# Spreading the eight transposes of a token tile between the matmuls of a later tile, in the last stage of a fused attention and feed-forward kernel

### What does this kernel compute?

```python
x = masked_attention(q, k, v, proj)            # 2 x 8 heads, 768 positions of 64 -> 1536 tokens x 512
for e in range(4):                             # four experts, weighted by p
    out += p[:, e:e+1] * (relu(x @ w1[e]) @ w2[e])
# the last stage, 12 tiles of 128 tokens:
h = out @ w_in                                 # 512 -> 1024
ex = np.exp(h - max(h)); solu = h * ex / (sum(ex) + 1e-9)
ln = (solu - mean(solu)) / np.sqrt(var(solu) + 1e-6) * g_ln
return ln @ w_out                              # 1024 -> 512
```

### What does the change do?

In the nine steps the eight transposes of tile t are no longer issued as a block ahead of the hidden columns of tile t+3. Two of them go between the three matmuls of each of the four blocks of the first hidden half. The waits, the operands and the number of instructions are otherwise the same; the waits for tile t+3 now come ahead of the transposes of tile t, and the wait for tile t's norm stands behind the first matmul. Tiles 9 to 11 use `turn_rows` as before.

```diff
+            def turn_block(t, r, f):
+                return pe.transpose(bank[:, turned_bank(t) + f // 4, (f % 4) * P:(f % 4 + 1) * P],
+                                    z_of(t, r)[:, f * P:(f + 1) * P], ident[:])
+
+            def rows_ready(t):
+                pe.wait_ge(n_done, t + 1)
+                if turned_bank(t) == NT0:
+                    pe.wait_ge(nt_lo_done, 2 * t + 1)
...
+            def turn_and_hide(t, r, ahead, r_ahead):
+                pe.wait_ge(x2_split, ahead + 1)
+                pe.wait_ge(z_done, ahead - 1)
+                for d in range(DB):
+                    hi, lo = (w[0][:].rearrange("p (f k) -> p f k", f=FB // 2)[:, :, d * P:(d + 1) * P] for w in (w_hi, w_lo))
+                    pe.matmul(bank[:, 2 * r_ahead, :], x2_hi[r_ahead][:, d, :], hi, start=(d == 0), stop=False)
+                    if d == 0:
+                        rows_ready(t)
+                    turn_block(t, r, 2 * d)
+                    pe.matmul(bank[:, 2 * r_ahead, :], x2_hi[r_ahead][:, d, :], lo, start=False, stop=False)
+                    mm = turn_block(t, r, 2 * d + 1)
+                    if d == DB - 1:
+                        mm.then_inc(nt_full, 1)
+                    pe.matmul(bank[:, 2 * r_ahead, :], x2_lo[r_ahead][:, d, :], hi, start=False, stop=(d == DB - 1))
+                hidden_half(ahead, r_ahead, 1).then_inc(u_full, 1)
...
             def step(t, r):
-                turn_rows(t, r)
-                hidden(t + 3, 1 - r)
+                turn_and_hide(t, r, t + 3, 1 - r)
                 project(t, r)
```

More of the change, by code:

```diff
@@ L1087, in _, with hidden_block, turn_rows @@
                             down(n, e, f - 2)
+            def hidden_block(t, r, c, d):
+                hi, lo = (w[c][:].rearrange("p (f k) -> p f k", f=FB // 2)[:, :, d * P:(d + 1) * P] for w in (w_hi, w_lo))
+                pe.matmul(bank[:, 2 * r + c, :], x2_hi[r][:, d, :], hi, start=(d == 0), stop=False)
+                pe.matmul(bank[:, 2 * r + c, :], x2_hi[r][:, d, :], lo, start=False, stop=False)
+                return pe.matmul(bank[:, 2 * r + c, :], x2_lo[r][:, d, :], hi, start=False, stop=(d == DB - 1))
             def hidden_half(t, r, c):
                 for d in range(DB):
[L1092 to L1095, removed]
-                return mm
+                    mm = hidden_block(t, r, c, d)
+                return mm
+            def turn_block(t, r, f):
[5 more added lines that the diff above has]
+                    pe.wait_ge(nt_lo_done, 2 * t + 1)
+            def turn_rows(t, r):
+                rows_ready(t)
+                for f in range(FB):
+                    mm = turn_block(t, r, f)
+                mm.then_inc(nt_full, 1)
             def hidden(t, r):
```

### What did one profiled run look like?

How to read it: one execution, slowest core, us unless ns; L and a number is a source line. 1 busy time by engine, 2 the same in 40 slices (tenths; PEclk the granted TensorE clock), 3 DMA queues, 4 the chain that set the end, 5 groups by cost and what they waited for, 6 DMA issues and landing times.

```text
span 906.6 us, 12938 instructions
## 1 busy us (share of the span) xinstructions
PE 887.6 (98%) x4416; PEld 762.9 (84%) x4416; DVE 375.9 (41%) x731; ACT 283.1 (31%) x585; POOL 371.0 (41%) x371
## 2 busy tenths in 40 slices
PE   4999999999999999999999999999999999999998
PEld 3999999999888888888888888888888888788886
DVE  4988898889412121212121211212121213755563
ACT  3888888888311111111010101011111111223222
POOL 4487655663572046602066401167220397411110
PEclk9999999999999999999999999999999999999999
DMA  8666668753340002100012100012100021000001
GB/s 242 170 186 165 186 182 214 196 131 90 91 186 0 0 23 93 70 0 0 0 46 93 46 0 0 0 69 80 36 0 0 0 84 55 12 24 23 12 23 47
DMA packets 25641, 65.22 MB, mean 72 GB/s; under 512 B 5536, under 2 KB 7712, under 8 KB 25480
## 3 DMA queue, kind: packets, MB, share of 16 engines
q1 hardware_dynamic: 23304, 59.12, 22.3%
q10 hardware_dynamic: 2304, 5.70, 2.5%
HBM read 36.80 MB, written 3.31 MB: 44 GB/s over the span
## 4 chain that ended last, share of the span: by engine, by line
PE 95%; DVE 2%; issue 2%; ACT 1%; POOL 1%; SPq 0%; DMA 0%; DVEq 0%; ACTq 0%; POOLq 0%
PE bank L1060 10%; PE bank L1073 10%; PE bank L1062 10%; PE bank L1075 10%; PE bank L1061 10%; PE bank L1074 10%; PE bank L1018 8%; PE bank L995 7%; PE bank L1006 7%; PE bank L1121 2%; PE bank L1123 2%; PE bank L1122 2%; PE bank L979 2%; PE bank L1093 2%; PE bank L1095 2%; PE bank L1094 2%
## 5 line engine op out<-in xcount | busy, mean ns | idle before, releaser
L892 DVE SCALAR_TENSOR_TENSOR g_lo<-bank,g_hi 128x512 fp32r<-128x512 f32 x96 | 66.4, 691 | 344.3 <-ACT g_hi L732 344.3
L732 ACT ACTIVATE g_hi<-bank 128x512 fp32r<-128x512 f32 x96 | 57.4, 598 | 456.9 <-PE bank L1062 456.9
L564 POOL TENSOR_TENSOR y_acc<-y_acc,y_part 128x512 f32<-128x512 f32 x48 | 60.9, 1306 | 270.0 <-DVE y_part L898 270.0
L829 DVE TENSOR_TENSOR pt_lo<-bank,pt_hi 128x384 fp32r<-128x384 f32 x192 | 97.3, 549 | 2.3 <-ACT pt_hi L668 2.3
L822 DVE TENSOR_SCALAR_CACHE_REDUCE masked<-bank 128x768 f32<-128x768 f32 x96 | 91.6, 956 | 15.2 <-PE bank L995 8.8
L659 ACT ACTIVATE prob<-masked,row_min 128x768 f32<-128x768 f32 x96 | 90.1, 939 | 9.4 <-issue 5.4
L668 ACT ACTIVATE pt_hi<-bank 128x384 fp32r<-128x384 f32 x192 | 84.1, 491 | 27.4 <-PE bank L1006 27.4
L1006 PE MATMUL bank<-ident,prob 128*128 128x128 f32 x576 | 79.3, 272 | 1.3 <-DVE pt_lo L829 1.1
L1060 PE MATMUL bank<-x_hi,wa_hi 128*128 x192 | 74.8, 390 | 0.0
L1062 PE MATMUL bank<-x_hi,wa_lo 128*128 x192 | 74.7, 389 | 0.0
L1073 PE MATMUL bank<-g_hi,wa_hi 128*128 128x512 f32 x192 | 74.7, 389 | 0.0
(11 more groups left out here) (137 smaller groups left out, 1675.1 us busy)
## 6 DMA issues: line engine op xcount, KB each, us to landing
w_raw<-weights_in SPq DMA_DIRECT2D x40, 512.0 KB, 3.3
q_hihi<-q_hi SPq DMA_DIRECT2D x30, 192.0 KB, 4.3
k_raw<-k_t SPq DMA_DIRECT2D x8, 384.0 KB, 5.3
v_raw<-v_in SPq DMA_DIRECT2D x8, 384.0 KB, 5.0
k_himask<-k_hi SPq DMA_DIRECT2D x16, 192.0 KB, 4.7
k_hilo<-k_hi SPq DMA_DIRECT2D x16, 192.0 KB, 4.7
k_hilo<-k_lo SPq DMA_DIRECT2D x16, 192.0 KB, 4.9
rec_wide<-rec_rows SPq DMA_DIRECT2D x16, 192.0 KB, 3.3
```

Of the source, the lines that this page charges most:

```text
L829: dve.tensor_tensor(pt_lo[:, m % PT, :], turned(m), f32(pt_hi[:, m % PT, :]), ALU.subtract).then_inc(pt_lo_done, 1)
```

### What were the times without the change?

| | before |
|---|---|
| median of three runs | 908.88 us (908.77 to 910.08) |
| the profiled execution | 908.57 us, span 906.6 us |
| granted TensorE clock | 1.0 of full speed |
| TensorE matmul busy | 887.6 us, 98% of the span |
| VectorE busy | 375.9 us, 41% |
| ScalarE busy | 283.1 us, 31% |
| GpSimd busy | 371.0 us, 41% |

### What was predicted before the run?

The prediction took TensorE to bound the last stage and summed 0 in the steady state and 2.5 us at the end: 908.9 + 2.5 = 911.4 us. It predicted 911.3 us, 8 times in 10 between 908.3 and 913.3.

### Did it help?

The edit cost 0.6% of the run time.

The changed kernel takes 914.1 us (913.95 to 916.94, six runs) beside 909.16 us for the kernel before, measured again with it: ratio 1.006, 95% interval 1.0047 to 1.0074, 4.9 us slower. The profiled execution took 913.95 us, its span grew from 906.6 to 911.9 us, and its mean granted clock is 0.996.

What follows compares the result with a forecast made beforehand.

Steps and rivals of the forecast that it cites:

- The end of the transposes comes 2.5 us later in a step: In each step, eleven matmuls of 0.23 us now precede the transposes' end; in the last such step VectorE's chain starts 2.5 us later.
- In the steps before it the lateness is slack: In the middle steps the later end costs nothing, since VectorE idles 3.27 us before each tile's subtraction.
- The wait grows to 3.5 us and what stands behind it merely ends 2.5 us later: After the last such step, TensorE's 0.98 us wait grows to about 3.5 us; the projections behind it end 2.5 us later.
- Sum in the steady state: 0: In the last stage's steady steps, with a transpose at 0.11 us, the change gains or loses 0 us.
- The way to the other side, half the price for a transpose between long matmuls: Transposes between long matmuls cost 0.055 us; 72 give back 4.0 us, time 907.4 us; faster by over 0.2% had chance 0.11.

### Why was the prediction right in direction and too small?

The main cause of the 4.9 us is the late end of the transposes in the last step that has hidden columns to compute: it makes TensorE wait 3.28 us in place of 0.98 us for VectorE's subtraction of tile 9, so that the projection of tile 9 starts 2.46 us later, and by the end of that wait TensorE's granted clock has fallen to half (0.50), which makes this projection 1.56 us longer (7.11 us in place of 5.55). With this one step alone changed the kernel took 912.94 us, and with this one step alone put back 909.97 us, beside 909.1 to 909.2 us before.

- *The end of the transposes comes 2.5 us later in a step, VectorE's chain behind it shifts by that, and the last projections with it.* Right, in mechanism and size, up to the start of the projection of tile 9: the subtraction of tile 9 came 2.46 us later against the end of the ninth step. With the eight transposes in one block behind the eleventh matmul, late but not spread, the wait was the same 3.29 us and the kernel took 912.63 us.
- *In the steps before it the lateness is slack.* Right: from the second step on TensorE waited for nothing until the ninth was over, and VectorE still idled 3.35 us before its subtraction.
- *The wait grows to 3.5 us and what stands behind it merely ends 2.5 us later.* This is the step that failed. The wait was read nearly right (3.28 us), but what stands behind it was taken at its old length, the projection at 5.55 us with full clock; the price of the clock was put at nothing, without a reason. The projection took 7.11 us: the granted clock was 0.50 from 889.5 to 891 and matmuls were 0.43 us apart. These 1.56 us were left out of the sum. With twelve matmuls added to fill the wait the projection took 5.53 us and the kernel 912.41 us, 1.7 us less than the change, though it computes more. The trace of the kernel before showed full clock (1.00) behind a wait of 0.98 us; it did not say what a wait three times as long does to it, and the prediction did not ask.
- *Sum in the steady state: 0.* No run shows this term; the runs showed 0.8 us in its place for the nine steps. A spread transpose costs 0.115 us, and a step grew from 11.79 to 11.88 us. In the first step TensorE waits for VectorE anyway (1.27 us, 0.39 before the change); it cost 0.13 us more. This is nearly right: with the ninth step alone put back, 0.85 us were left (0 to 1.8 us by the interval). With the block kept together behind the eleventh matmul a step took 11.77 us, so it is the spreading that costs these 0.09 us a step.
- *The way to the other side, half the price for a transpose between long matmuls.* It did not come. A transpose started as soon behind a long matmul as another matmul would (0.24 us), but the matmul behind every single transpose held the next instruction back for 0.31 us in place of 0.23, as the one behind a block of eight does. What sets these 0.31 us is not shown.

By terms: 2.46 us wait + 1.56 us half clock + 0.8 us steps = 4.8 us, beside 4.9 us measured. The prediction had the first term alone, and the kernel with the wait filled measured about what the first and the third give (909.1 + 2.46 + 0.8 = 912.4 us; 912.41 measured).

### What carries over to other kernels?

Moving work within a step moves the moment its consumers may start; look for the last step, where the slack of the steady state ends, and add the delay there. Where an added wait falls on TensorE, ask whether it will come back at full clock, and price the stretch behind the wait at half clock too (here the granted clock was 0.50 behind 3.28 us and 1.00 behind 0.98 us). Short transposes between long matmuls saved nothing in this kernel: 0.115 us each when spread, 0.11 in a block. The rows put the wait down to the order of the work: tile 9's subtraction stands on VectorE behind the softmax of tile 11 (it starts at 888.74, 0.06 us after the start of that softmax's last instruction), and its copy to `nt_hi` on ScalarE behind the exponentials of tile 11 (it starts at 887.88). Taking tile 9 first on both engines was not tried.

### What did the runs show of the hardware that had not been expected?

- Behind an idle time of 3.28 us TensorE ran at half clock (granted clock 0.50) for about 3.3 us, with matmul starts 0.43 us apart, and lost 1.56 us; behind one of 0.98 us, and of 0.56 us with the filler, the granted clock stayed at 1.00. Sixteen transposes stand directly ahead of the idle time of 3.28 us and of that of 0.98 us; no run parts their share in the fall from that of the idle time.
- The half clock did not always begin with the first matmul behind the wait, and the more of it fell on the projection's matmuls, the longer that took: about 2.8 us of it in the run with the ninth step alone changed, 3.3 in the change, 3.4 with the block kept together. With the ninth step alone changed the clock fell 0.6 us before the end of the wait, and the projection took 888.43 to 895.32, 6.89 us. With the block kept together it fell 0.7 us after it: the first three matmuls still started 0.31 and 0.23 us apart (888.44, 888.75, 888.98), the half clock came at about 889.2, and the projection took 888.44 to 895.62, 7.18 us. One of the six runs of that kernel (912.43 us) has a mean granted clock of 1.000, while the profile with the ninth step alone changed, which has a single such stretch, has a mean of 0.998: in that run the clock seems not to have fallen at all.
- Behind waits of one length the clock was not always the same. At the start of the kernel, in code that is the same in all six kernels profiled, TensorE waits 2.33 us for its operands. In the profile of the changed kernel the matmuls behind it ran at half clock (granted clock 0.50 between 16 and 19 us), in that of the kernel before at full clock (1.00). The two come to the wait differently: in the changed kernel the pairs of matmuls ahead of it, first 0.64 us apart, had become faster before the wait began (the last pair is recorded with 0.51 us in place of 0.84); before the change all of them ran at the slow pace, though the granted clock is shown as 1.00 there. The other four profiles keep to this: three speed up ahead of the wait and fall to half behind it, the one with the ninth step alone changed does neither.
- The 0.47 us by which the profile of the changed kernel comes later to the last stage may come from this fall, which is not shown: the two profiles without it reach the last hidden columns of tile 2 at 775.09 and 775.17, the four with it at 775.14, 775.50, 775.54 and 775.56.
- A transpose spread between matmuls costs 0.115 us, 5% more than one in a block (0.109 in the block behind the eleventh matmul); why was not tried.
